# Folds of a Fourier batch by diagonal sums on VectorE

## What was changed

The fold of a half took two steps before: the even one added the features d and 256 - d within each of the half's two groups of rows, the odd one subtracted them; two further steps then joined the groups. Now a first step adds each group's features d to the other group's features 256 - d (`pairs`, the diagonal sums), and a second step adds and subtracts the two results. A fold has six steps of two instructions in place of eight, all of the same size. The half of `xin` is now read by the first step alone, and SyncE waits for that step before it loads the next half. In `batch` the steps have new places.

```diff
@@ -65,6 +65,7 @@
 EVEN_N = (1, 3, 5)
 ODD_N = (0, 2, 4)
 RING = 8
+FOLDS = 6
 PREP = (7, 0, 1, 2, 3, 4, 5, 6)
 STAGE = ("own6", "own6", "own2", "own6", "own4", "own5", "own6", "dead")
 TAIL = 3
@@ -286,7 +287,8 @@
 
 
     xin = carve([P, 2, 2 * NC, D])
-    sides = carve([P, 2, 2, 2, NC * P])
+    pairs = carve([P, 2, 2, NC * P])
+    sides = carve([P, 2, 2, NC * P])
     assert used[0] <= 3 * WEXP
     used[0] = 3 * WEXP
     folds = carve([P, 4, NC, P])
@@ -384,9 +386,9 @@
 
         e = PREP[i]
         if e == 0:
-            eng.wait_ge(sm["fold"], 8 * (B - 1) + 4)
+            eng.wait_ge(sm["fold"], FOLDS * (B - 1) + 3)
         elif e < 3:
-            eng.wait_ge(sm["fold"], 8 * B)
+            eng.wait_ge(sm["fold"], FOLDS * B)
         elif e < 6:
             eng.wait_ge(sm["s_done"], 8 * B)
         for j in range(i):
@@ -420,7 +422,7 @@
                 if prior:
                     sp.wait_ge(sm["w_lo"], 2 * prior[-1] + 2)
                 elif STAGE[i] == "own2":
-                    sp.wait_ge(sm["fold"], 8 * B)
+                    sp.wait_ge(sm["fold"], FOLDS * B)
                 elif STAGE[i] in ("own4", "own5"):
                     sp.wait_ge(sm["s_done"], 8 * B)
                 elif STAGE[i] == "dead":
@@ -436,7 +438,7 @@
 
             def next_x(b, h):
 
-                sp.wait_ge(sm["fold"], 8 * (b - 1) + 2 * h + 2)
+                sp.wait_ge(sm["fold"], FOLDS * (b - 1) + 2 * h + 1)
                 load_x(b, h)
 
             load_x(0, 0)
@@ -782,31 +784,28 @@
             def fold(b, i):
 
 
-                if i < 4:
-                    h, odd = i // 2, i % 2
-                    if odd == 0:
-                        dve.wait_ge(sm[f"x_in{h}"], 16 * b + 16)
-                    if i == 0 and later(b, 1):
-                        dve.wait_ge(sm["fold"], 8 * b)
+
+
+                h, j = i // 2, i - 4
+                if i == 0 or i == 2:
+                    dve.wait_ge(sm[f"x_in{h}"], 16 * b + 16)
+                    if later(b, 1):
+                        dve.wait_ge(sm["fold"], FOLDS * (b - 1) + 2 * h + 2)
                     for s in range(2):
-                        xs = xin[:, h, s * NC:(s + 1) * NC]
-                        last = v.tensor_tensor(sides[:, odd, h, s].rearrange("p (c d) -> p c d", d=P), xs[:, :, 1:P + 1],
-                                               xs[:, :, D - 1:P - 1:-1], ALU.subtract if odd else ALU.add)
-                    last.then_inc(sm["fold"], 1)
-                elif i < 6:
-                    odd = i - 4
-                    dve.wait_ge(sm["fold"], 8 * b + 3 + odd)
-                    for h in range(2):
-                        last = v.tensor_tensor(sides[:, odd, h, 0], sides[:, odd, h, 0], sides[:, odd, h, 1],
-                                               ALU.subtract if odd else ALU.add)
-                    last.then_inc(sm["fold"], 1)
+                        last = v.tensor_tensor(pairs[:, h, s].rearrange("p (c d) -> p c d", d=P),
+                                               xin[:, h, s * NC:(s + 1) * NC, 1:P + 1],
+                                               xin[:, h, (1 - s) * NC:(2 - s) * NC, D - 1:P - 1:-1], ALU.add)
+                elif i < 4:
+                    dve.wait_ge(sm["fold"], FOLDS * b + i)
+                    for q in range(2):
+                        last = v.tensor_tensor(sides[:, q, h], pairs[:, h, 0], pairs[:, h, 1],
+                                               ALU.subtract if q else ALU.add)
                 else:
-                    j = i - 6
-                    dve.wait_ge(sm["fold"], 8 * b + 6)
+                    dve.wait_ge(sm["fold"], FOLDS * b + 4)
                     for q in range(2):
-                        last = v.tensor_tensor(folds[:, 2 * j + q].rearrange("p c d -> p (c d)"), sides[:, q, 0, 0],
-                                               sides[:, q, 1, 0], ALU.subtract if j else ALU.add)
-                    last.then_inc(sm["fold"], 1)
+                        last = v.tensor_tensor(folds[:, 2 * j + q].rearrange("p c d -> p (c d)"), sides[:, q, 0],
+                                               sides[:, q, 1], ALU.subtract if j else ALU.add)
+                last.then_inc(sm["fold"], 1)
 
             def spectrum(b, cl):
 
@@ -970,26 +969,24 @@
                 ahead(1)
                 if first:
                     feature_0(0)
+                spectrum(b, 1)
                 ahead(2)
-                spectrum(b, 1)
-                ahead(3)
                 if first:
                     feature_0(1)
                 else:
                     largest(b - 1, opp)
                     route_first(b - 1, opp)
                 spectrum(b, 2)
-                ahead(4)
+                ahead(3)
                 if first:
                     feature_0_turned()
                 else:
                     route_b(b - 1, T1, ids[:], opp, oob[:])
-                ahead(5)
-                ahead(6)
+                ahead(4)
                 if prep is not None:
                     weight_scales(prep)
                 spectrum(b, 3)
-                ahead(7)
+                ahead(5)
                 if prep is not None:
                     weight_high(prep)
                     weight_low(prep, 0)
@@ -998,7 +995,7 @@
             fold(0, 0)
             fold(0, 1)
             start()
-            for i in range(2, 8):
+            for i in range(2, FOLDS):
                 fold(0, i)
             gates()
             batch(0, 0, first=True)
@@ -1082,7 +1079,7 @@
 
                 cl, s = u // 2, u % 2
                 if u % 4 == 0:
-                    pe.wait_ge(sm["fold"], 8 * b + 7 + cl // 2)
+                    pe.wait_ge(sm["fold"], FOLDS * b + 5 + cl // 2)
                 if isinstance(b, int) and b == 0 and s == 0:
                     pe.wait_ge(sm[f"tabs{cl}"], 16)
 

```

## What the kernel has to compute

```python
X = np.fft.fft(x, axis=1)
X = np.fft.fft(X, axis=2)
x = X.real.astype(np.float32).reshape(B * S, D)
# each of the two layers, for every expert e:
mask = expert_idx == e
h = np.maximum(x[mask] @ w1[e], 0.0)
out[mask] = gate_w[mask, None] * (h @ w2[e])
```

## The kernel as it stood

| | before |
|---|---|
| median of three runs | 2778.15 us (2778.01 to 2784.16) |
| the profiled execution's own time | 2784.51 us |
| its span in the profile | 2782.7 us |
| TensorE busy | 2593.8 us, 93% |
| VectorE busy | 1640.9 us, 59% |
| ScalarE busy | 1140.4 us, 41% |
| GpSimd busy | 738.1 us, 27% |

### Its profile

The page is one execution under the profiler, slowest core; times in us unless marked ns, Lnnn a source line. Parts: engine busy times, 40 slices in busy tenths (PEclk is TensorE's granted clock), DMA queues, the critical chain, the costliest instruction groups (busy, mean ns, idle before and its releaser), DMA issues. The chain is left out here.

```text
span 2782.7 us, 79332 instructions
## 1 busy us (share of the span) xinstructions
PE 2593.8 (93%) x21956; PEld 2247.6 (81%) x21957; DVE 1640.9 (59%) x5481; ACT 1140.4 (41%) x2732; POOL 738.1 (27%) x715
## 2 busy tenths in 40 slices
PE   6878649999999999999999949999999999999997
PEld 4556448888888888888888738888888888888886
DVE  6988655788787777787877723333333333333332
ACT  1545544555444555454544413333333333333332
POOL 0577741222222222222222201111111111111111
PEclk9889759999999999999999979999999999999999
DMA  7454752222222222222221351111111111111110
GB/s 290 176 176 152 261 163 70 84 76 76 76 76 74 77 76 80 76 76 75 76 73 61 152 191 47 48 49 44 49 47 47 49 48 46 50 45 49 46 45 18
DMA packets 97764, 243.07 MB, mean 87 GB/s; under 512 B 17469, under 2 KB 40009, under 8 KB 90960
## 3 DMA queue, kind: packets, MB, share of 16 engines
q1 hardware_dynamic: 66400, 163.59, 18.7%
q0 software_dynamic: 29040, 75.94, 7.6%
q10 hardware_dynamic: 2176, 2.11, 0.3%
HBM read 144.14 MB, written 101.24 MB: 88 GB/s over the span
## 5 line engine op out<-in xcount | busy, mean ns | idle before, releaser
L1423 PE MATMUL m_y_ps<-wall,m_h 128*128 x9888 | 1133.0, 275 | 6.3 <-ACT m_h L1489 2.8
L1399 PE MATMUL m_h_ps<-m_xT,wall 128*128 128x256 f16 x9888 | 1118.6, 273 | 6.7 <-issue 3.4
L1423 PEld LDWEIGHTS m_y_ps<-wall,m_h 128*128 128x128 f16 x9888 | 962.3, 98 | 140.8 <-issue 11.3
L1399 PEld LDWEIGHTS m_h_ps<-m_xT,wall 128*128 x9888 | 969.0, 98 | 124.1 <-issue 7.9
L1489 ACT ACTIVATE m_h<-m_h_ps 128x512 f16<-128x512 f32 x824 | 484.0, 598 | 867.9 <-PE m_h_ps L1399 866.6
L1596 DVE SCALAR_TENSOR_TENSOR m_h<-m_h_ps,m_h 128x512 f16<-128x512 f32 x824 | 550.8, 689 | 379.7 <-ACT m_h L1489 363.1
L1772 POOL DMA_INDIRECT rows<-m_xout,m_dest x206 | 233.8, 1135 | 850.4 <-DVE m_xout L1680 817.0
L1772 POOL DMA_INDIRECT out<-m_xout,m_dest x206 | 200.3, 972 | 964.3 <-ACT m_xout L1497 931.0
L526 POOL DMA_INDIRECT rows<-rowbuf,dest x192 | 224.2, 1168 | 152.2 <-ACT rowbuf L569 102.4
L1508 ACT ACTIVATE m_sq<-m_y_ps 128x256 f32<-128x256 f32 x206 | 77.0, 379 | 355.4 <-PE m_y_ps L1423 355.4
L1497 ACT ACTIVATE m_xout<-m_y_ps,m_sc 128x256 f32<-128x256 f32 x412 | 172.2, 471 | 121.0 <-DVE m_sc L1632 109.8
(11 more groups left out here) (221 smaller groups left out, 1744.6 us busy)
## 6 DMA issues: line engine op xcount, KB each, us to landing
m_xin<-rows SPq DMA_DIRECT2D x206, 258.0 KB, 2.6
wall<-in_x_fold SPq DMA_DIRECT2D x16, 1536.0 KB, 8.8
m_wf<-in_moe_w SPq DMA_DIRECT2D x32, 512.0 KB, 5.7
w_parts<-m_wparts SPq DMA_DIRECT2D x16, 1024.0 KB, 8.7
wall<-w_parts SPq DMA_DIRECT2D x16, 1024.0 KB, 13.8
wall<-in_moe_w SPq DMA_DIRECT2D x28, 512.0 KB, 7.3
w2t<-in_w_turned SPq DMA_DIRECT2D x16, 512.0 KB, 4.7
rows<-m_xout,m_dest POOLq DMA_INDIRECT x206, 3.0
```

Source lines behind the costliest of these rows:

```text
L1399: last = t.matmul(h_ps[:, f // 2, f % 2, :], w[:, wp, c, f * P:(f + 1) * P], xT[:, par, xp, c, :], start=(n == 0), stop=(n == 3 * KC - 1))
L1423: last = t.matmul(y_ps[:, r, 0:cols], h[:, par, hp, f, r * P:(r + 1) * P], w[:, wp, f, 0:cols], start=(n == 0), stop=(n == 3 * FC - 1))
```

## Forecast, written ahead of the run

The prediction took the transform's closed loop of 36.1 us a batch to set the pace, with GpSimd's scatters capping the gain. 2778 - 15 (five batches) - 3.6 (start) was rounded to 2760 us, range 2748 to 2775.

## On the chip

The edit hardly moved the run time (+0.35%).

The changed kernel takes 2791.20 us (median of 7 runs, 2787.59 to 2791.53), the kernel before in the same comparison 2780.22 us (7 runs, 2778.01 to 2784.16). The ratio is 1.0035, with a 95% interval from 1.0023 to 1.0046: slower by about 10 us, where faster by 18 had been forecast. The profiled execution after has a span of 2789.4 us, against 2782.7.

A forecast was written before the change was run, and what follows sets the result against it.

The forecast's parts named there:

- only move forward: Tail of the transform phase and both expert phases: claimed only to start earlier, with no term of their own in the sum.
- a half's load issued earlier: Transform batches: load needs only the first step, done some 5 us earlier; eighth scatter may land about 3 us earlier.
- a round of the transform's loop would shrink by 3 us: Transform's closed loop, targets to targets: from 36.1 to about 33 us; some five batches gain 3 us each, 15 us.
- The floor that had been named: GpSimd in the transform: 24 scatters of 1.27 us each, 30.5 us a batch, cap the loop's gain.
- four folds less at the start: Start of the kernel: TensorE's first unit waits for VectorE until 28.76; four folds less there give 3.6 us.
- the 3.8 us of VectorE: Each transform batch: four folds of 0.953 us removed, mostly beside the loop, in gaps where VectorE waits for TensorE.
- The way to the slower side that had been named: Transform: earlier load delays all eight scatters, loop grows 2 us in five batches, 2785 us; slower by over 0.3%: chance 0.05.

## Review

### Why the prediction was wrong

The main cause of the measured outcome is not in the transform. With 18 instructions fewer ahead of it, the first expert layer's loop on VectorE begins 1342 instructions into the stream in place of 1360. From there each jump back to the loop's start pauses VectorE for 5.4 to 6.5 us in place of 3.9 to 4.6, and one more fetch of instructions is seen for each jump (111 against 105 over six jumps). TensorE, which is otherwise busy there nearly without a gap, waits 9.1 us more over the six jumps, and behind five of them its granted clock falls, which costs 1.4 to 1.7 us each. Between the two traces the rest of the span grew by 15.1 us, and the transform's gain of 8.4 us doesn't pay for it. (That is 6.7 us more; the medians part by 11.0, because the traced execution before was itself 4.3 us above its median.)

It was shown both ways. With 18 instructions of filler (waits that are already fulfilled, no work) that put the loop back, the changed kernel took 2773.5 us in place of 2791.2, and with 9 of filler 2771.4. The kernel before, with its old folds and 110 of filler that move its loop to 1470, 128 instructions behind 1342, took 2794.3 us, against 2779.5 us without filler. So by the medians the place costs 15 to 20 us, and the change itself gains 6 to 8 us when the loop begins at a good place. That a pause is long because VectorE needs one more fetch is read from the number and the times of the fetches; where the stream's blocks begin was not seen.

Point by point:

- The step that failed: the tail of the phase and both expert phases were to "only move forward", and their time was carried over at no cost, because nothing in them was changed. It was assumed, not read. They grew by 15.1 us. The kernel before showed what could have warned: pauses of 3.9 to 4.6 us on VectorE with no releaser once a round, and instruction fetches in the same stretch.
- The prediction said that a half's load issued earlier lets the eighth scatter land sooner. That was right: from the eighth scatter until ScalarE goes on it is 4.0 us in place of 6.3. With the 18 instructions of filler and the load put back to its old time, the kernel took 2778.4 us against 2773.5.
- That a round of the transform's loop would shrink by 3 us, for 15 us in five batches, was mis-sized: it measured 1.2 us a round, 8.2 us over seven rounds. The 3 us of sooner landing were taken over whole, but before the change the routing on VectorE waited for the tiles behind the landed scatters only 11.6 us in all, and after it still 6.5 us; the rest of ScalarE's shorter waits was slack, and VectorE's wait for TensorE, 14.5 us more, came to stand in the loop. The floor that had been named was mis-sized as well: GpSimd's 24 scatters at 1.27 us, 30.5 us a batch, took the shortest scatter for the mean, and the batch that was read took 33.2 us.
- That four folds less at the start give 3.6 us was wrong. TensorE's first unit did start 2.7 us earlier (26.08 for 28.76), but VectorE's next step waited for the second batch's load until 31.65, as before, and the first targets were 0.4 us later.
- That the 3.8 us of VectorE that the change removes from a batch lie mostly beside the loop was right: VectorE's busy time fell by 32.8 us (1640.9 to 1608.1), and with the load put back to its old time the seven rounds took 256.7 us, against 258.3 and 256.4 in two traces with the old folds.
- The way to the slower side that had been named, the earlier load delaying all eight scatters, did not occur. The time ended on that side for another reason; the chance of 0.05 for slower left no room for effects outside the changed code.

### What to carry to other kernels

A change of the number of instructions ahead of a long loop can change what the loop costs, with no change to the loop: compare a large loop's rounds before and after, and look for idle time without a releaser at its jump back and for the count of instruction fetches. When a local change moves the time the wrong way, a filler of harmless instructions that puts the later code back to its old place tells the change from its side effect. A gain in one phase should be read at the boundary to the next phase, not in the total alone.

### What the runs showed of the hardware that had not been expected

- In every round of VectorE's loop of 961 instructions the queue of instruction fetches carried some 14 fetches of 8192 bytes, and some 15 where the pause at the jump back was long. (Other engines' fetches are among them; that a part is VectorE's is read from their times, 18 us apart, the time of 128 of its instructions.) Begun at 1342 or at 1470 instructions (128 apart) the loop paused 5.4 to 6.5 us a jump with 111 fetches, begun at 1351 or 1360 it paused 3.8 to 4.8 us with 105.
- In these traces a wait of TensorE at the jump did not tell by its length alone whether the granted clock fell behind it. With the loop begun at 1360, in the changed kernel with 18 of filler, it fell behind a wait of 1.26 us and, with the load put back too, stayed up behind one of 1.30. Begun at 1342 it stayed up behind 1.81 us, begun at 1470 it stayed up behind 2.12 and 2.15 us and fell behind 1.98 and 2.00.
